# Attention into a gated MLP on one core: v and x are turned by VectorE in 32x32 blocks, v is loaded in quarters two tiles ahead, x passes through DRAM

**Profile.** The page is one execution under the profiler, slowest core; times in us unless marked ns, Lnnn a source line. Parts: engine busy times, 40 slices in busy tenths (PEclk is TensorE's granted clock), DMA queues, the critical chain, the costliest instruction groups (busy, mean ns, idle before and its releaser), DMA issues.

```text
span 1371.4 us, 18262 instructions
## 1 busy us (share of the span) xinstructions
PE 1352.4 (99%) x6592; PEld 1151.1 (84%) x6592; DVE 647.8 (47%) x1200; ACT 533.7 (39%) x1008; POOL 0.8 (0%) x7
## 2 busy tenths in 40 slices
PE   8989999999999999999999999999999999999998
PEld 6878888888888888888899888888888888888888
DVE  4865455454545545454444434444444444344343
ACT  5654344344343443333343333333333333333332
POOL 0000000000000000000000000000000000000000
PEclk9999999999999999999999999999999999999999
DMA  8830210202202011011011011010010110110100
GB/s 290 292 123 1 62 46 15 61 0 61 61 0 61 0 31 31 0 32 27 1 32 27 0 32 31 0 31 7 24 31 0 31 31 0 31 31 0 27 16 12
DMA packets 74502, 54.49 MB, mean 40 GB/s; under 512 B 51426, under 2 KB 68322, under 8 KB 74466
## 3 DMA queue, kind: packets, MB, share of 16 engines
q1 hardware_dynamic: 74466, 54.01, 13.6%
HBM read 41.68 MB, written 12.32 MB: 39 GB/s over the span
## 4 chain that ended last, share of the span: by engine, by line
PE 96%; DMA 1%; DVE 1%; ACT 1%; issue 0%; SPq 0%; DVEq 0%; ACTq 0%
PE ps_gate L356 28%; PE ps_val L356 28%; PE ps_out L356 28%; PE ps_aux L356 7%; PE ps_aux L365 2%; PE ps_aux L408 1%; PE ps_aux L431 1%; DMA raw<-in_k_dram 1%; PE ps_out L365 0%; DVE hid L841 0%; ACT hid_hi L613 0%; DVE stage L963 0%; ACT s_acc L563 0%; DVE wo_lo L874 0%; ACT a_hi L570 0%
## 5 line engine op out<-in xcount | busy, mean ns | idle before, releaser
L841 DVE TENSOR_TENSOR hid<-ps_val,sg 128x512 f32<-128x512 f32 (+1 forms) x288 | 195.8, 680 | 405.1 <-PE ps_val L356 401.2
L613 ACT ACTIVATE hid_hi<-hid 128x512 fp32r<-128x512 f32 (+1 forms) x288 | 179.5, 623 | 445.9 <-DVE hid L841 445.9
L846 DVE TENSOR_TENSOR hid_lo<-hid,hid_hi 128x512 fp32r<-128x512 f32 (+1 forms) x288 | 196.2, 681 | 201.6 <-ACT hid_hi L613 201.6
L609 ACT ACTIVATE sg<-ps_gate 128x512 f32<-128x512 f32 (+1 forms) x288 | 170.1, 591 | 254.3 <-PE ps_gate L356 253.2
L356 PE MATMUL ps_gate<-xt_hi,wgv_hi 128*128 128x512 f32 (+1 forms) x576 | 226.5, 393 | 1.8 <-DVE xt_lo L832 1.8
L356 PE MATMUL ps_out<-hid_hi,wo_hi 128*128 128x512 f32 (+1 forms) x576 | 221.9, 385 | 1.6 <-DVE hid_lo L846 1.2
L356 PE MATMUL ps_gate<-xt_lo,wgv_hi 128*128 128x512 f32 (+1 forms) x576 | 222.2, 386 | 0.0
L356 PE MATMUL ps_val<-xt_hi,wgv_hi 128*128 128x512 f32 (+1 forms) x576 | 222.2, 386 | 0.0
L356 PE MATMUL ps_val<-xt_hi,wgv_lo 128*128 128x512 f32 (+1 forms) x576 | 222.0, 385 | 0.0
L356 PE MATMUL ps_gate<-xt_hi,wgv_lo 128*128 128x512 f32 (+1 forms) x576 | 221.9, 385 | 0.0
L356 PE MATMUL ps_val<-xt_lo,wgv_hi 128*128 128x512 f32 (+1 forms) x576 | 221.9, 385 | 0.0
(11 more groups left out here) (102 smaller groups left out, 1047.7 us busy)
## 6 DMA issues: line engine op xcount, KB each, us to landing
v_in<-in_v_dram SPq DMA_DIRECT2D x22, 512.0 KB, 4.3
out_dram<-stage SPq DMA_DIRECT2D x88, 128.0 KB, 2.4
raw<-in_q_dram SPq DMA_DIRECT2D x21, 512.0 KB, 4.2
raw<-in_k_dram SPq DMA_DIRECT2D x21, 512.0 KB, 5.3
stage<-in_moe_w_out_dram SPq DMA_DIRECT2D x6, 256.0 KB, 3.0
raw<-in_q_dram SPq DMA_DIRECT2D x3, 384.0 KB, 5.1
raw<-in_k_dram SPq DMA_DIRECT2D x3, 384.0 KB, 5.6
xn<-in_moe_w_gate_dram SPq DMA_DIRECT2D x3, 256.0 KB, 5.0
```

The costliest lines, as they stand in the source:

```text
L609: nc.scalar.activation(sg[:, s, 0:n * P], ps_gate[s][:, 0:n * P], ACT.Silu).then_inc(silu_done, 1)
L613: nc.scalar.activation(hid_hi[:, s, 0:n * P], hid[:, s, 0:n * P], ACT.Copy)\
L841: nc.vector.tensor_tensor(hid[:, s, 0:n * P], ps_val[s][:, 0:n * P], sg[:, s, 0:n * P], ALU.mult)\
L846: nc.vector.tensor_tensor(hid_lo[:, s, 0:n * P], hid[:, s, 0:n * P], fl(hid_hi[:, s, 0:n * P]), ALU.subtract).then_inc(hid_split, 1)
```

**Starting point.**

| f | before |
|---|---|
| 2, 3 | ACT, DVE: split q and k of a group of batch 1 (`split_hi` L619, `split_lo` L851), in steps 0 to 7 only ("groups") |
| 4 | PE `scores1` (24 matmuls of 256 columns), DVE `add_scores` L857, groups only |
| 5 | PE `turn_v`: 8 transposes of v by PE into `ps_aux` (L408); ACT `vt_hi` L577, DVE `vt_lo` L810 |
| 6 | PE `attend`: 24 matmuls of 256 columns, x = v @ a into `ps_aux`; ACT `x_squares` L586; DVE `add_squares` L724 (groups) |
| 7 | DVE `x_rms`: 12 small instructions for 1/rms (L818, L738 to L746) |
| 8 | `x_scale`: ACT L593 and DVE L825 write `xn` |
| 9 | PE `turn_x`: 8 transposes of `xn` into `ps_aux` (L431); ACT `xt_hi` L600, DVE `xt_lo` L832 |
| 10 | DVE `add_squares` (groups) |
| end | DVE turns the finished tile in 32x32 blocks, `ps_out` to `stage` (L963, two instructions); SP stores it in four DMAs of 128 KB whose rows are 256 B (L316) |

**Task.**

```python
def _attn_ref(q, k, v, tau):            # B, N, C = 2, 6016, 256
    qn = q / (np.linalg.norm(q, axis=1, keepdims=True) + 1e-06)
    kn = k / (np.linalg.norm(k, axis=1, keepdims=True) + 1e-06)
    s = kn.transpose(0, 2, 1) @ qn / tau        # C x C for each of the two batches
    s = s - s.max(-1, keepdims=True)
    a = np.exp(s)
    a /= a.sum(-1, keepdims=True) + 1e-09
    return v @ a
def _moe_ref(x, w_gate, w_val, w_out, rms_g):   # x: 12032 x 256, d_ff = 1536
    xn = x / np.sqrt(np.mean(x * x, axis=-1, keepdims=True) + 1e-06) * rms_g
    g = xn @ w_gate
    return (g / (1 + np.exp(-g))) * (xn @ w_val) @ w_out
```

**Change tried.**

- `v_tile` loads a tile as four DMAs of 128 KB. DMA q brings channels 64q to 64q+63 of all tokens of the tile to partitions 32q to 32q+31; a row in DRAM is now 64 channels, 256 B. Tile t+2 is loaded in step t (before: tile t+1), and tile 1 at the end of the opening stage.
- DVE turns v in 32x32 blocks, `v_in` to a new SBUF tile `xt_f` (also named `vt_f`), two instructions of 128x512. It reads every second channel, so channel 2p+h lies on partition p of half h. The turn is at f 2 (before: PE at f 5), `vt_hi` and `vt_lo` at f 3.
- `attend` moves from f 5/6 to f 5, `x_squares` to f 5, `x_rms` to f 6, `x_scale` to f 7. In steps 0 to 7 `scores1` and `add_scores` move from f 4 to f 9.
- x of tiles 1 to 23 is not turned by PE. SP waits for both halves of `x_scale`, stores `xn` to a DRAM tensor `x_rows` (one DMA of 512 KB, rows of 1 KB), waits for that store, and loads it back in four DMAs of 128 KB with 256 B rows. DVE turns it at f 9 into `xt_f`; `xt_hi` and `xt_lo` are at f 10. Tile 0's x is still turned by PE.
- The permuted channels go through the attention matrix: every stationary operand cut from k, in `raw_scores` and `scores1`, now takes every second channel (`every_h`), and `a_hi`, `a_lo` are written interleaved (`paired`).
- v of tile 0 is turned by DVE behind `fold_squares(0)` in the opening stage, and PE's 8 transposes there go.

```diff
+    x_rows = nc.dram_tensor("x_rows", [TC * P, C], f32, kind="Internal").ap()
+    x_st = x_rows.rearrange("(j p) c -> p j c", p=P)
+    x_ld = x_rows.rearrange("(m l) (i d) -> i l m d", l=BL, d=C // QUADS)
...
+        xt_f = sb("xt_f", [P, H, TC * P])
+        vt_f = xt_f
+        x_u = xn[:, :, :].rearrange("p j c -> p (j c)")
...
+        def every_h(ap, h):
+            return ap.rearrange("p (k h) -> p h k", h=H)[:, h, :]
...
         def v_tile(eng, b, tile, n, slot):
-            eng.dma_start(v_in[:, slot, 0:n * C].rearrange("p (j c) -> p j c", c=C),
-                          vv[b, :, bass.ds(TC * tile, n), :]).then_inc(v_loaded[slot], 16)
+            for q in range(QUADS):
+                eng.dma_start(v_in[q * BL:(q + 1) * BL, slot, 0:n * C].rearrange("l (m d) -> l m d", m=n * QUADS),
+                              vv[q, b, :, bass.ds(TC * QUADS * tile, n * QUADS), :]).then_inc(v_loaded[slot], 16)
...
+            def pass_x(x, scaled, held, n):
+                sp.wait_ge(xn_act, scaled)
+                sp.wait_ge(xn_dve, scaled)
+                sp.dma_start(x_st[:, 0:n, :], xn[:, 0:n, :]).then_inc(x_stored, 16)
+                sp.wait_ge(x_stored, held)
+                for q in range(QUADS):
+                    sp.dma_start(x_u[q * BL:(q + 1) * BL, 0:n * C].rearrange("l (m d) -> l m d", m=n * QUADS),
+                                 x_ld[q, :, 0:n * QUADS, :]).then_inc(x_loaded, 16)
...
                 for j in range(j0, n):
                     for c in range(H):
                         last = nc.tensor.matmul(banks[c][:, 0:C],
-                                                raw[:, r, 1, j * C + c * P:j * C + (c + 1) * P],
+                                                every_h(raw[:, r, 1, j * C:(j + 1) * C], c),
                                                 raw[:, r, 0, j * C:(j + 1) * C],
...
                     project(t, f - 1, n)
-                    if groups and f == 4:
-                        scores1(t, n)
...
-                        turn_v(t + 1, 1 - odd, i + odd + 1, nx)
-                    if nx and f == 6:
...
                         attend(t + 1, b + turns, nx)
-                    if nx and f == 9:
-                        turn_x(t + 1, nx)
+                    if groups and f == 9:
+                        pe.wait_ge(xn_act, t + 2)
+                        scores1(t, n)
...
+            def turn_v(x, slot, loads, n):
+                dve.wait_ge(v_loaded[slot], LOAD * loads)
+                for h in range(H):
+                    last = nc.vector.transpose(
+                        vt_f[:, h, 0:n * P].rearrange("p (m l) -> p m l", l=BL),
+                        v_in[:, slot, 0:n * C].rearrange("p (m l h) -> p h m l", h=H, l=BL)[:, h, :, :])
+                last.then_inc(v_turned, 1)
...
+            def turn_x(x, n):
+                dve.wait_ge(x_loaded, LOAD * x)
+                for h in range(H):
+                    last = nc.vector.transpose(
+                        xt_f[:, h, 0:n * P].rearrange("p (m l) -> p m l", l=BL),
+                        x_u[:, 0:n * C].rearrange("p (m l h) -> p h m l", h=H, l=BL)[:, h, :, :])
+                last.then_inc(x_turned, 1)
...
             fold_squares(0)
-            vt(0, TC, banks=ps_val)
+            turn_v(0, 0, 1, TC)
+            vt(0, TC)
...
-                        if f == 5:
+                        if f == 2:
+                            turn_v(t + 1, 1 - odd, i + odd + 1, nx)
+                        if f == 3:
                             vt(t + 1, nx)
+                        if f == 6:
+                            x_rms(t + 1, nx)
                         if f == 7:
-                            x_rms(t + 1, nx)
-                        if f == 8:
                             x_scale(t + 1, nx)
                         if f == 9:
+                            turn_x(t + 1, nx)
+                        if f == 10:
                             xt(t + 1, 1 - odd, nx)
```

More of the change, by code:

```diff
@@ L292, in _, with step @@
             raw_group(sp, 1, AHEAD, TC, 0)
-            def step(b, i, odd, n, nx, groups, soft):
+            v_tile(sp, 0, 1, TC, 1)
+            def pass_x(x, scaled, held, n):
[6 more added lines that the diff above has]
+                                 x_ld[q, :, 0:n * QUADS, :]).then_inc(x_loaded, 16)
+            def step(b, i, odd, n, nx, ny, groups):
                 t = value(2 * i + odd)
                 turned, stored = value(t + 1), value(t + 1)
+                scaled, held = value(t + 2), value(16 * (t + 1))
                 if groups:
@@ L301, in step @@
                     raw_group(sp, 1, t + 1 + AHEAD, TC, 1 - odd)
-                if nx:
[L303 to L312, removed]
+                if ny:
+                    over = isinstance(t, int) and b == 0 and t + 2 >= TILES
+                    y = t + 2 - TILES if over else t + 2 - TILES * b
+                    for q in range(QUADS):
+                        value(vv[q, b + over, :, bass.ds(TC * QUADS * y, ny * QUADS), :].offset * 4)
+                    sp.wait_ge(v_turned, turned)
+                    v_tile(sp, b + over, y, ny, odd)
+                if nx:
+                    pass_x(t + 1, scaled, held, nx)
                 sp.wait_ge(staged, stored)
@@ L322, in _ @@
                 for odd in range(2):
[L323 to L331, removed]
-                for odd in range(2):
-                    step(1, TILES // 2 + i, odd, TC, TC, False, False)
-            step(1, TILES // 2 + PAIRS, 0, TC, LAST, False, False)
-            step(1, TILES // 2 + PAIRS, 1, LAST, 0, False, False)
+                    step(0, i, odd, TC, TC, TC, True)
+            step(0, GROUP_PAIRS - 1, 0, TC, TC, TC, True)
+            step(0, GROUP_PAIRS - 1, 1, TC, TC, TC, False)
+            step(0, PAIRS - 1, 0, TC, TC, TC, False)
+            step(0, PAIRS - 1, 1, TC, TC, LAST, False)
+            step(0, PAIRS, 0, TC, LAST, TC, False)
+            step(0, PAIRS, 1, LAST, TC, TC, False)
+            with sp.Fori(0, PAIRS - 1) as i:
+                for odd in range(2):
+                    step(1, TILES // 2 + i, odd, TC, TC, TC, False)
+            step(1, TILES - 2, 0, TC, TC, TC, False)
+            step(1, TILES - 2, 1, TC, TC, LAST, False)
+            step(1, TILES - 1, 0, TC, LAST, 0, False)
+            step(1, TILES - 1, 1, LAST, 0, 0, False)
             for slot in range(2):
@@ L388, in norms @@
                         i = 2 * w + h
[L389 removed]
+                        part = every_h(fold2[:, w, :], h) if w else fold2[:, w, h * P:(h + 1) * P]
+                        nc.tensor.matmul(ps[:, i:i + 1], part, ones[:, 0:1],
                                          start=True, stop=True)
@@ L401, in spread @@
                 last.then_inc(qb_mm, 1)
[L403 to L410, removed]
             def attend(x, b, n, half=False):
@@ L595, in x_scale, with xt @@
                 last.then_inc(xn_act, 1)
-            def xt(x, slot, n):
+            def xt(x, slot, n, banks=None):
                 act.wait_ge(x_turned, x + 1)
                 for h in range(H):
-                    last = nc.scalar.activation(xt_hi[:, slot, h, 0:n * P], ps_aux[h][:, 0:n * P], ACT.Copy)
+                    src = banks[h][:, 0:n * P] if banks else xt_f[:, h, 0:n * P]
+                    last = nc.scalar.activation(xt_hi[:, slot, h, 0:n * P], src, ACT.Copy)
                 last.then_inc(xt_hi_done, 1)
```

72 lines of the change are left out of this document (42 added, 30 removed).

**Estimate beforehand.** PE was taken to bound the kernel, busy 99% of the span. Terms -40.7 + 3 (opening) + 1.3 (step 0) + 2 (steps 9 and 10) + 0 = -34.4 us gave 1337.3 us, range 1331 to 1356.

**After the run.** Run time went down by 2.2%.

| | before | after |
|---|---|---|
| median of the runs | 1371.66 us | 1343.14 us (1338.13 to 1343.76) |
| profiled execution: own time, span | 1373.21, 1371.4 us | 1343.76, 1342.0 us |
| granted TensorE clock over the span | 0.997 | 0.992 |

The ratio of the times is 0.978, with a 95% interval of 0.977 to 0.980: 28.5 us less, where 34.4 were forecast (1337.3 us). The four runs of the changed kernel don't agree as those of before did: one took 1338.13 us at a clock of 0.996, three 1342.7 to 1343.8 at 0.992 to 0.994.

What follows compares the result with a forecast made beforehand.

Steps and rivals of the forecast that it cites:

- Removed work: PE's transposes of v and x in tiles 1 to 23: 1.81 us per full tile, 40.7 us less in all.
- The passage of x: Store of x to DRAM, wait and four loads back, before DVE's turn: 8.2 us expected, hidden with 1.3 us of room.
- The room of 9.5 us: From x_scale's end, time for x's trip through DRAM before PE notices at block 10; 10.2 us in steps 0 to 7.
- Rival 1: x's trip through DRAM takes 9.5 to 11.2 us, late for PE; at 10.3 us the time is 1350; chance 0.14.
- rival 2: x's trip through DRAM takes over 11.2 us, stopping PE every step: slower than before, 1412 at 13 us; chance 0.03.
- The opening: Tile 0's v turned by DVE lengthens the chain to a_lo, and its DMAs may delay later groups: +3 us, 1 to 6.
- Step 0: Already late from weight pieces; two DVE inserts of 1.3 us less the room cost 1.3 us, between 0 and 3.
- steps 9 and 10: fold_squares and inverse_roots make block 4 late in one, exponentials ahead of xt_hi delay the other: 2 us, 0 to 3.
- Stationary operands with every second channel: Strided weight loads in the opening's fp32 matmuls and scores1's f32r: cost taken as 0, 43 us by a doubled load.
- Rival 3: Every second channel slows weight loads: slower than before, 1380 at twice the load, chance 0.06; partly, 1347, chance 0.04.
- rival 4: DVE's turn costs double; steps 0 to 7 overrun the room: 8 to 12 us with the opening, 1348; chance 0.09.
- The 1.4 us of lateness at block 4 of steps 0 to 7: DVE's turn, splits and vt_lo make block 4 1.4 us late against 1.73 of room: cost 0, at most 3 us.

**Why the prediction was right, and where it was off.**

- **Removed work.** 1.81 us for each full tile was measured as 1.80 to 1.82 in the regular steps. Reading PE's pace from starts gave it; the mean durations of the transposes (273 ns x 16 = 4.4 us) would have given more than twice as much.
- **The passage of x.** 8.2 us expected, 7.2 to 7.7 measured: the store was mis-sized, 2.9 us for 4.0, and the loads, 4.2 to 4.7, took a little back. The room of 9.5 us was right to 0.1 (the run with a second store). The room in steps 0 to 7 was added up wrongly: 9.5 + 2.9 - 1.4 is 11.0, not 10.2, and in that run a passage of 11.09 us in step 0 made no wait for `hid_lo`, one of 11.91 in step 1 a wait of 0.43. Rival 1 did not come about in full steps. Its price was too low: it counted one late wait a step, and the run showed two. So rival 2's point of no gain, put at 11.2 us, lies at 10.1 to 10.6: there the ratio to before was 1.000.
- **The step that failed** is the sentence "Steps 8 to 22 ... the passage has 9.5 us", which took all of them for full steps. Step 11 makes a full x of tile 12 beside the short blocks of tile 11. Between the scale and the due time lie two blocks and a little more, so their 1 us each less takes away 2.5 to 3 us of the room, while the passage there took 8.5 us (712.43 to 720.91). That cost 45.73 - (43.05 - 1.81) = 4.5 us, forecast as 0: 2.6 us of late start and about 1.7 of half-level clock behind the stop. With the stop at 1.85 us and the clock up (the opening as before) step 11 lasted 44.14. Turning this one tile by PE gave 3.45 back, with PE's 0.9 paid. Why the four loads took 5.5 us there instead of 4.2 to 4.7 stays open.
- **The opening.** +3 (1 to 6) forecast, +4.8 measured in the profiled execution. The reason was given a wrong weight: DVE's chain (2.4 us) was to be the main part, DMA's delay 1 or 2 us. The sign named for it, PE's wait before tile 0's attention at 4.5 to 6 us, did not come: it was 2.45. Two openings with the full clock throughout can be compared, DVE's turn with four DMAs (80.88) and PE's with one (79.96): chain, delay and the 8 transposes saved come to 0.9 us together. (The 82.34 of the kernel before has two half-level stretches in it, so it is no measure.) The loss is PE's idle time for the group that v holds up, and above all the half-level clock after it, 3 to 6 us when it comes. That +4.8 lies inside the forecast's 1 to 6 is therefore luck: the same code gave first `hid` from 80.88 to 87.87. It would also explain the changed kernel's own spread, one run at 1338.1 with clock 0.996 and three near 1343; there is no profile of the fast one, so for that run this is inferred.
- **Step 0** cost 0.8 us (1.3 forecast), **steps 9 and 10** 0.3 and 0.8 (2 together). The misses have both signs, +4.5 and +1.8 against -0.5 and -0.9, and leave the total 5.9 us short of the forecast.
- **Stationary operands with every second channel.** No cost. PEld of the changed kernel, which answers the earlier trace rows:

```profile
L396 PEld LDWEIGHTS ps_aux<-raw 128*128 128x128 f32 x184 | 37.6, 205 | 6.6 <-DMA raw<-in_k_dram 2.4
```

205 ns against 198, and 44 of these matmuls in a row took 9.66 us, 0.22 each as before. Rival 3 fell. The rule on 16-byte lines in the Trainium skill (SBUF, State Buffer, Door 1: The DMA port swizzle) agrees with this row, but for the 7 ns.
- **DVE's turn costs double** (rival 4): no, 687 ns. The 1.4 us of lateness at block 4 of steps 0 to 7, with 0.3 us to spare, came out as 0.54 us to spare and no cost.
- **256 B rows.** Four loads of 128 KB with such rows landed 4.2 to 4.7 us after the first issue in steps 12 to 21, at or a little over the upper end of the 3.4 to 4.3 us of the stores. The Trainium skill (DMA: Bandwidth & Descriptors, Specifications) puts the full rate at 512 B and up; the trace agrees as far as its sums go, 22.2% of the DMA engines' time in 1342.0 us for 77.6 MB against 13.6% in 1371.4 us for 54.0 MB before, 11% more for each MB.

The sum by measured terms: -40.7 + 4.8 + 0.8 + 1.1 + 4.5 = -29.5 us, and the spans differ by 29.4.

**What to carry to other kernels.**

When a step hands work to a neighbour of another size, work out the room of each wait in the smallest step, not in the usual one: here one short tile cost 4.5 us. A wait that is late once can be late at several deadlines of the same step, so the price beyond the room is found by following everything behind it in the queue. In a stage where DMA is saturated, look at what stands in the queue ahead of the transfer that the busiest engine waits for: here a group that came 3 us late brought stretches at the half-level clock with it, and most of the time lost was theirs. And compare two variants of such a stage only where the clock did the same in both.

**What the runs showed of the hardware that I had not expected.**

- PE's idle time of 3 us and more for a late group was followed by the half-level clock (0.50), for about 3.5 to 10 us, in four of five profiles with the same opening, and 2.6 us was not in the fifth. The first `hid` came 3 to 7 us later for it. The same kind of idle time did not always have the same sequel: 2.45 us before tile 0's attention was followed by some 3.4 us at 0.50 in four of these profiles and not in the fifth, and in step 11 2.44 us was and 1.85 us (the opening as before) was not.
- While the DMA engines were at a share of 0.9 to 1.0, the issue of a DMA with 256 B rows held SP for 0.96 us instead of 0.48, and the load of q behind it (512 KB) for 1.69 us. Beside the same share, loads of q and k with no such DMAs ahead of them held SP for 0.33 to 0.44 us. With the order changed, the four took 0.57 us each and the load behind them 4.25.
- A store of 512 KB from SBUF to DRAM, with 1 KB rows, landed in 2.9 us, faster than the load of the same shape in 4.0.
